# Level scores over all 64 queries, both heads' states in one product, and another order of TensorE's steps

**Profiler page.** The page is one execution under the profiler, slowest core; times in us unless marked ns, Lnnn a source line. Parts: engine busy times, 40 slices in busy tenths (PEclk is TensorE's granted clock), DMA queues, the critical chain, the costliest instruction groups (busy, mean ns, idle before and its releaser), DMA issues.

```text
span 582.6 us, 20447 instructions
## 1 busy us (share of the span) xinstructions
PE 527.2 (90%) x8921; PEld 468.2 (80%) x8921; DVE 401.0 (69%) x574; ACT 217.8 (37%) x398; POOL 47.6 (8%) x117
## 2 busy tenths in 40 slices
PE   4689897898898989799989858999999999999997
PEld 3578787797787978697673317999999999999997
DVE  2578677767695787775264249977777777777773
ACT  3135344444453444433465034232232232322322
POOL 6111111111020111110000010000000000000000
PEclk9999778859885776955999997999999999999999
DMA  7645555556564564412169990001010010100101
GB/s 123 114 108 120 119 114 135 131 119 138 113 147 100 119 138 111 113 49 65 56 220 357 386 337 1 1 8 47 0 54 0 0 54 0 54 0 0 55 1 54
DMA packets 122172, 56.26 MB, mean 97 GB/s; under 512 B 102256, under 2 KB 115568, under 8 KB 121712
## 3 DMA queue, kind: packets, MB, share of 16 engines
q1 hardware_dynamic: 122096, 55.11, 35.8%
HBM read 50.38 MB, written 4.72 MB: 95 GB/s over the span
## 4 chain that ended last, share of the span: by engine, by line
PE 81%; issue 5%; DVE 4%; DMA 4%; SPq 3%; ACT 2%; DVEq 0%; ACTq 0%
PE level_ps L476 14%; PE turn_ps L446 9%; PE y_ps L566 6%; PE level_ps L782 6%; PE level_ps L783 6%; PE y_ps L782 6%; PE level_ps L784 6%; PE y_ps L784 6%; PE y_ps L783 6%; PE y_ps L554 3%; DMA w_out_raw<-in_moe_w_out 3%; PE level_ps L505 3%; PE turn_ps L526 3%; PE turn_ps L762 2%; PE turn_ps L537 2%
## 5 line engine op out<-in xcount | busy, mean ns | idle before, releaser
L476 PEld LDWEIGHTS level_ps<-qk 48*64 48x64 f32 x3840 | 86.9, 177 | 19.4 <-issue 18.9
L476 PE MATMUL level_ps<-qk 48*64 48x32 f32 x3840 | 94.1, 255 | 6.0 <-issue 5.6
L1005 DVE TENSOR_TENSOR qk<-qk,totals 112x768 f32<-112x768 f32 x64 | 60.9, 952 | 36.2 <-PE level_ps L476 36.0
L1238 DVE TENSOR_TENSOR g_lo<-g,g_hi 128x512 fp32r<-128x512 f32 x96 | 66.5, 693 | 3.3
L446 PE MATMUL turn_ps<-ident,raw 128*112 128x128 f32 x288 | 57.6, 354 | 10.8 <-DMA raw<-in_f_logit 4.7
L782 PE MATMUL level_ps<-w_out_hi,g_hi 128*128 128x384 f32 x192 | 65.6, 342 | 0.9 <-DVE g_lo L1238 0.9
L783 PE MATMUL level_ps<-w_out_lo,g_hi 128*128 128x384 f32 x192 | 65.5, 341 | 0.0
L782 PE MATMUL y_ps<-w_out_hi,g_hi 128*128 128x384 f32 x192 | 65.3, 340 | 0.0
L784 PE MATMUL level_ps<-w_out_hi,g_lo 128*128 128x384 f32 x192 | 65.2, 340 | 0.0
L784 PE MATMUL y_ps<-w_out_hi,g_lo 128*128 128x384 f32 x192 | 64.5, 336 | 0.0
L783 PE MATMUL y_ps<-w_out_lo,g_hi 128*128 128x384 f32 x192 | 64.5, 336 | 0.0
(11 more groups left out here) (139 smaller groups left out, 782.9 us busy)
## 6 DMA issues: line engine op xcount, KB each, us to landing
w_sb<-in_moe_w SPq DMA_DIRECT2D x48, 256.0 KB, 3.7
w_first<-in_moe_w SPq DMA_DIRECT2D x4, 1536.0 KB, 7.4
raw<-in_f_logit SPq DMA_DIRECT2D x32, 144.0 KB, 3.2
raw<-in_q SPq DMA_DIRECT2D x32, 144.0 KB, 3.0
raw<-in_k SPq DMA_DIRECT2D x32, 144.0 KB, 3.0
vt<-in_v SPq DMA_DIRECT2D x32, 144.0 KB, 3.1
w_second<-in_moe_w SPq DMA_DIRECT2D x3, 1536.0 KB, 12.7
out_rows_dram<-out_rows SPq DMA_DIRECT2D x24, 192.0 KB, 1.9
```

The source lines that it names most:

```text
L476: mm = pe.matmul(ps[BK * b:BK * (b + 1), a * 512 + c * HALF:a * 512 + (c + 1) * HALF], qk[n % RING][r, 2, t0:t0 + BK], moving(r, t0), star ...
L1005: dve.tensor_tensor(x, x, t, ALU.mult).then_inc(moved[lv], 1)
L1238: dve.tensor_tensor(g_lo[ft % 4][:, :], g[ft % 2][:, :], g_hi[ft % 4][:, :].bitcast(F32), ALU.subtract).then_inc(parts_done, 1)
```

**Starting point.**

| what | value |
|---|---|
| median of 3 runs | 583.15 us (581.12 to 584.26) |
| profiled execution, its own time | 584.29 us |
| span of the profile | 582.6 us |
| PE, DVE, ACT busy over the span | 527.2, 401.0, 217.8 us |
| mean granted clock of TensorE, share of full | 0.895 |
| 60 to 100 us: PE, DVE, ACT busy; clock | 34.24, 29.77, 16.54 of 40 us; 0.77 |
| 220 to 260 us: PE, DVE, ACT busy; clock | 36.37, 30.97, 17.49 of 40 us; 0.76 |
| 300 to 330 us: PE busy; DMA share, rate | 27.83 of 30 us; 1.00, 346 GB/s |
| 400 to 583 us: PE busy; clock | 179.32 of 183 us; 1.00 |

**Computes.**

```python
f = 1.0 / (1.0 + np.exp(-f_logit))
for t in range(S):
    state = f[:, :, t, :, None] * state + np.einsum('bhd,bhe->bhde', k[:, :, t], v[:, :, t])
    y[:, :, t] = np.einsum('bhd,bhde->bhe', q[:, :, t], state)
...
logits = x @ phi                      # x: 3072 x 384, phi: 384 x 32
slot_input = softmax(logits, 0).T @ x
h = np.maximum(slot_input[e] @ w1[e], 0.0);  slot_out[e] = h @ w2[e]     # 8 experts, 384 -> 1024 -> 384
x = softmax(logits, 1) @ slot_out
...
h = x @ w_in;  g = h - np.tanh(h);  return g @ w_out                     # 384 -> 2048 -> 384
```

**Change tried.** Levels 1 and 3 to 6 take all 64 queries of a block as the moving operand, where they took the 32 that matter; the merges pick these out of the wider result. ScalarE copies the carried states of both heads into a zeroed tile, where they stand on the two diagonal blocks of a 112 x 112 matrix, and `across` makes one product for both heads of a block boundary in place of two: 11 products for 22. On TensorE level 1 comes before the transposition of the next unit's gates, and `within` before `turn_ends`. On VectorE the second merge by token comes ahead of the second move. The first weights of expert 6 are loaded after the last `across`, since the states' tiles now stand where they go; those of expert 7 go, piece by piece, where the last pieces went. The placement of tiles and the merges on ScalarE are cut from the diff.

```diff
@@ -99,15 +99,19 @@
+    states = at("states", [P, NB - 1, R], F32, region_c - 2 * expert_bytes + 3 * state_bytes)
...
@@ -340,23 +342,27 @@
                              phi[h * D:(h + 1) * D, :]).then_inc(consts_loaded, 16)
             for u in range(2):
                 load_values(u)
-            early = (E - 1) * 2 * KC
+            early = (E - 2) * 2 * KC
             for n in range(UNITS):
                 turn_loads(n, range(early)[3 * (n - 1):3 * n] if n else [])
             sp.wait_ge(gates_turned, UNITS)
             sp.wait_ge(queries_turned, UNITS)
             sp.wait_ge(keys_turned, UNITS)
-            load_w1([early])
+            late = early + 2 * KC
+            load_w1([late])
             sp.wait_ge(scored[3], UNITS)
-            load_w1([early + 1])
+            load_w1([late + 1])
             sp.wait_ge(scored[4], UNITS)
-            load_w1([early + 2])
+            load_w1([late + 2])
             sp.wait_ge(scored[5], UNITS)
-            load_w1([early + 3])
+            load_w1([late + 3])
             sp.wait_ge(scored[6], UNITS)
-            load_w1([early + 4])
+            load_w1([late + 4])
             sp.wait_ge(own_done, UNITS)
-            load_w1([early + 5])
+            load_w1([late + 5])
+            for b in range(2):
+                sp.wait_ge(y_done[b], UNITS)
+            load_w1(range(early, late))
 
             for j in range(EG):
                 sp.wait_ge(x_turned, (j + 1) * NC)
@@ -432,6 +438,8 @@
             for n in range(UNITS):
                 for lv in range(3, LEVELS + 2):
                     products(n, lv)
+                if n == 0:
+                    pool.memset(states[:], 0.0).then_inc(states_cleared, 1)
 
             for n in range(FF // 512):
                 pool.wait_ge(w_slots_split[0], n + 1)
@@ -467,13 +475,13 @@
 
             def level(n, lv, moving):
 
-                ps, cols = level_bank(n), HALF
+                ps = level_bank(n)
                 for c in range(NC):
                     for b in range(2):
                         t0 = c * CH + b * BK
                         for a in range(2):
                             r = slice(HP * a, HP * a + D)
-                            mm = pe.matmul(ps[BK * b:BK * (b + 1), a * 512 + c * HALF:a * 512 + (c + 1) * HALF],
+                            mm = pe.matmul(ps[BK * b:BK * (b + 1), a * 512 + c * BK:a * 512 + (c + 1) * BK],
                                            qk[n % RING][r, 2, t0:t0 + BK], moving(r, t0), start=True, stop=True)
                 mm.then_inc(scored[lv], 1)
 
@@ -484,10 +492,7 @@
                 if n >= 2:
                     pe.wait_ge(merged[LEVELS], n - 1)
 
-                def even(r, t0):
-                    return qk[n % RING][r, 0, t0:t0 + BK].rearrange("p (m two h) -> p m two h", two=2, h=2)[:, :, 0, :]
-
-                level(n, 1, even)
+                level(n, 1, lambda r, t0: qk[n % RING][r, 0, t0:t0 + BK])
 
             def level_2(n):
 
@@ -508,12 +513,7 @@
             def level_n(n, lv):
                 pe.wait_ge(moved[lv - 1], n + 1)
                 pe.wait_ge(merged[lv - 1], n + 1)
-                h = 1 << (lv - 1)
-
-                def second(r, t0):
-                    return qk[n % RING][r, 1, t0:t0 + BK].rearrange("p (m two h) -> p m two h", two=2, h=h)[:, :, 1, :]
-
-                level(n, lv, second)
+                level(n, lv, lambda r, t0: qk[n % RING][r, 1, t0:t0 + BK])
 
             def turn_ends(n):
 
@@ -557,14 +557,13 @@
                 mm.then_inc(within_done, 1)
 
             def across(n):
-                pe.wait_ge(states_made, n + 1)
+
+                pe.wait_ge(states_set, n + 1)
                 pe.wait_ge(within_done, n + 1)
                 for t in range(1, NB):
                     c, b = t // 2, t % 2
-                    for a in range(2):
-                        r = slice(HP * a, HP * a + D)
-                        mm = pe.matmul(y_at(c, b, a), state[r, :, t - 1], qk[n % RING][r, 1, t * BK:(t + 1) * BK],
-                                       start=False, stop=True, skip_group_check=True)
+                    mm = pe.matmul(y_ps[b][0:R, c * BK:(c + 1) * BK], states[0:R, t - 1, :],
+                                   qk[n % RING][0:R, 1, t * BK:(t + 1) * BK], start=False, stop=True, skip_group_check=True)
                     if t >= NB - 2:
                         mm.then_inc(y_done[b], 1)
 
@@ -594,13 +593,13 @@
             pe.wait_ge(consts_made, 2)
             pe.wait_ge(pads_made, 3)
             for n in range(-1, UNITS + 1):
+                if there(n):
+                    level_1(n)
                 if there(n + 1):
                     turn_gates(n + 1)
-                if there(n):
-                    level_1(n)
                 if there(n - 2):
+                    within(n - 2)
                     turn_ends(n - 2)
-                    within(n - 2)
                 if there(n - 1):
                     level_n(n - 1, 4)
                 if there(n - 2):
@@ -837,6 +836,19 @@
                                        turn_ps[0:R, b * 512:b * 512 + m * D].rearrange("p (c d) -> p d c", d=D), ACT.Copy)
                 x.then_inc(own_kept, 1)
 
+            def take_states(n):
+
+                act.wait_ge(states_made, n + 1)
+                if n:
+                    act.wait_ge(y_done[0], n)
+                    act.wait_ge(y_done[1], n)
+                else:
+                    act.wait_ge(states_cleared, 1)
+                for a in range(2):
+                    r = slice(HP * a, HP * a + D)
+                    x = act.activation(states[r, :, r], state[r, :, :].rearrange("p d t -> p t d"), ACT.Copy)
+                x.then_inc(states_set, 1)
+
             def spread_decays(n):
 
                 act.wait_ge(totals_made, n * TOTALS + TOTALS)
@@ -859,9 +871,9 @@
                 for b in range(2):
                     for i in range(2):
                         r = slice(BK * b + HALF * i, BK * b + HALF * i + 16)
-                        src = level_bank(n)[r, :].rearrange("p (a x) -> p a x", a=2)[:, :, 0:LC]
+                        src = level_bank(n)[r, :].rearrange("p (a x) -> p a x", a=2)[:, :, 0:2 * LC]
                         x = act.activation(scores[n % 2][r, :, :, HALF * i + 16:HALF * (i + 1)],
-                                           src.rearrange("p a (c i t) -> p a c i t", c=NC, i=2)[:, :, :, i, :], ACT.Copy)
+                                           src.rearrange("p a (c x t) -> p a c x t", c=NC, x=4)[:, :, :, 2 * i + 1, :], ACT.Copy)
                 x.then_inc(merged[5], 1)
 
             def merge_32(n):
@@ -905,6 +919,7 @@
             take_ends(UNITS - 1)
             take_own(UNITS - 1)
             take_x([0])
+            take_states(UNITS - 1)
             take_x([2])
             take_y(UNITS - 1)
             act.activation(small[0:1, 8:9], one[0:1, 0:1], ACT.Exp)
@@ -1043,9 +1058,15 @@
                         dve.wait_ge(within_done, n - 1)
                 if n == 0:
                     dve.wait_ge(masks_made, MASK_STEPS * (odd + 1))
-                dst = scores[n % 2][:, :, :, :].rearrange("p a c (m two) -> p a (c m) two", two=2)[:, :, :, odd]
-                msk = masks[:, odd, :].bitcast(U32).unsqueeze(1).to_broadcast([P, 2, LC])
-                dve.copy_predicated(dst, msk, banks_at(n, 0)).then_inc(merged_odd if odd else merged_even, 1)
+                if odd:
+                    dst = scores[n % 2][:, :, :, :].rearrange("p a c (m two) -> p a (c m) two", two=2)[:, :, :, 1]
+                    msk = masks[:, 1, :].bitcast(U32).unsqueeze(1).to_broadcast([P, 2, LC])
+                    dve.copy_predicated(dst, msk, banks_at(n, 0, LC)).then_inc(merged_odd, 1)
+                else:
+                    dst = scores[n % 2][:, :, :, :].rearrange("p a c (m i j) -> p a (c m) i j", i=2, j=2)[:, :, :, :, 0]
+                    msk = masks[:, 0, :].bitcast(U32).rearrange("p (m i) -> p m i", i=2)
+                    src = banks_at(n, 0, 2 * LC).rearrange("p a (m j i) -> p a m j i", j=2, i=2)[:, :, :, 0, :]
+                    dve.copy_predicated(dst, msk.unsqueeze(1).to_broadcast([P, 2, LC // 2, 2]), src).then_inc(merged_even, 1)
 
             def merge(n, lv):
                 dve.wait_ge(scored[lv], n + 1)
@@ -1058,7 +1079,10 @@
                     dve.wait_ge(masks_made, MASK_STEPS * (lv + 1))
                 h = 1 << (lv - 1)
                 dst = scores[n % 2][:, :, :, :].rearrange("p a c (n two h) -> p a (c n) two h", two=2, h=h)[:, :, :, 1, :]
-                src = banks_at(n, level_columns(lv)).rearrange("p a (m h) -> p a m h", h=h)
+                if lv == 2:
+                    src = banks_at(n, LC, LC).rearrange("p a (m h) -> p a m h", h=h)
+                else:
+                    src = banks_at(n, 0, 2 * LC).rearrange("p a (m two h) -> p a m two h", two=2, h=h)[:, :, :, 1, :]
                 msk = masks[:, lv, :].bitcast(U32).rearrange("p (m h) -> p m h", h=h)
```

(31 more changed lines are left out.)

**Forecast.** The prediction took TensorE to bound the attention, the first 290 us. 11 us saved and 8 us added gave 3 us saved; with order and late weights, 583 - 3 - 4 + 2 = 578 us, range 562 to 594 us.

**After the run.** New time over old: 1.029, so slower.

The changed kernel took 601.34 us (median of 10 runs), the kernel before 583.71 us (median of 10). The ratio is 1.029, with a 95% interval of 1.025 to 1.034: slower by 2.9%. The profiled execution took 599.59 us with a span of 597.9 us. A ratio leaves out executions over 1.5% above the fastest of their kernel, so it can differ a little from the ratio of the medians.

A forecast was written before the change was run, and what follows sets the result against it.

The forecast's parts named there:

- 11 us saved: In the attention's products across: 352 wide records take 27 us where 704 narrow ones took 38.6 us.
- The stated upper bound of 100 ns: Products across: at most half of a transposition's 200 ns for each wide record, 35 us for all 352.
- The copy takes 1.3 us, 0.7 us past the start, partly hidden: ScalarE's states copy between scan and products across: 1.3 us, 0.7 us past their earlier start; other TensorE work hides part.
- Doubling the columns costs 8 us: Five of six levels on TensorE: twice the columns cost about 2 ns a record, 8 us in all.
- The new order takes up 4 us: Order of steps in the attention: it takes up waits, such as level 2's 7.0 us on the merge; 4 us gained.
- The late weights add 2 us: Before the mixture: the late weights of one expert, 1.5 MB, add 2 us of loading.
- The way to slower that had been named: Attention: each level over 0.2 us dearer per unit, copy delaying each unit 0.7 us, 597 us; slower had chance 0.27.

**Why the prediction was wrong.**

The forecast was 578 us, and the kernel took 601.3 us. Two steps of it failed on the way across the blocks. It booked 11 us saved by half the products, and their busy time grew by 20.3 us; and it put the copy of the states at nothing in its sum, where TensorE waited 13.9 us for it. The table puts the parts of the change together; each ratio is to the kernel before, and each clock is that of one profiled execution.

| parts of the change in the kernel | ratio | clock, 60 to 260 us |
|---|---|---|
| none | 1 | 0.76 |
| wider levels | 0.978 | 0.95 |
| order and late weights | 0.986 | 0.80 |
| order, late weights, wider levels | 0.982 | 0.93 |
| the same, with copy and narrow products from it | 0.989 | 0.84 |
| the same, with wide products and no copy | 0.977 | 0.89 |
| all (copy and wide products) | 1.029 | 0.80 |
| order, late weights, copy and wide products; levels of 32 columns | 1.088 | 0.74 |

**The main cause.** The new way across the blocks (ScalarE copies the carried states, and then one product with 112 x 112 weights serves both heads) makes the kernel slower: with it alone undone the changed kernel took 569.1 us in place of 601.3 us. TensorE waited 13.9 us for the copy before the products, and the 352 records were busy for 58.9 us, where 704 narrow ones (48 x 48 weights, one product a head) had taken 38.6 us in the kernel before. It takes both halves. With the copy and narrow products the kernel took 573.7 us, with wide products and no copy (and a tile of zeros in its place) 570.1 us. Busy time of these products and TensorE's idle time before them add up to 38.8 us with both halves undone, 46.5 us with the copy alone, 46.2 us with the wide products alone and 73.0 us with both: the 34.2 us between the first and the last come close to the 32.2 us between the two kernels. Two limits go with this. The narrow products behind the copy read contiguous weights and were cheaper than those of before (32.2 us for 38.6 us), so some of the copy's own cost may hide in that run. The run without the copy also multiplies zeros and frees the scan of a wait; what these two do to its time and clock was not tried.

Why the two halves together cost more than their sum is shown in part. In the sample unit of the trace TensorE waited 1.84 us, the granted clock went from 1.00 to 0.52 (the lower level is 1.2 GHz), and the 22 records took 4.25 us, or 193 ns each, where they take 2.38 us, or 108 ns, at full clock. All 8 waits of over 0.7 us in that trace stood before products of 3.83 to 4.37 us; of the 8 units with a shorter wait or none, 5 took 2.38 us. So the wait mostly comes just ahead of a step that takes nearly twice as long at the lower clock. That the wait itself lowers the clock is not shown. In one of the 8 the clock had fallen before the wait (0.57 in the 3 us ahead of the one at 62 us), 3 units were at the low clock without a long wait, and with the copy and narrow products 4 of 9 such waits were followed by products at or near their time at full clock. The Trainium skill, "TensorE: Matmul & The Clock Gate", Part 1, says that the gate is set by how busy the engine has been recently. The sample unit agrees with it, with 0.56 us of work in the 2.4 us before the fall; the clock over longer stretches does not follow TensorE's busy share (with the wider levels alone, 162.0 of 200 us at 0.95, where the kernel before had 178.6 us at 0.76).

**"11 us saved" by half the products: wrong in sign.** The forecast took 27 us for the 352 wide records, 77 ns each. A record measured 167 ns on average (58.9 us over 352), 108 ns at full clock and up to 199 ns at the lower one. The stated upper bound of 100 ns was already broken at full clock. It had been made by halving the time of a transposition, whose moving columns are twice those of the products; but the 112 columns of weights stay, and the load side was busy for 56.2 of the 58.9 us. The Trainium skill, "TensorE: Matmul & The Clock Gate", "LDWEIGHTS (loading the stationary operand)", gives a load's time as proportional to the columns of weights, 93 ns for 112 columns by its formula, an estimate; the trace's 108 ns a record at full clock is 16% above that. The forecast also used one price for both clocks. For the narrow products of before that is nearly right (2.27 us a unit at full clock and 2.58 us at the lower one), for the wide ones it is not (2.38 and 4.37 us).

**"The copy takes 1.3 us, 0.7 us past the start, partly hidden": too small, and left out of the sum.** The forecast added 583 - 3 - 4 + 2, with no term for the copy, though its own 0.7 us in 16 units make 11 us. The copy took 2.3 us a unit (1142 ns for 528 elements on average); the forecast had taken the price of a copy of another layout, 0.60 us for 480 elements. This one transposes the tile, reading at a step of 44 bytes; whether that made it dear was not tried. ScalarE is not the bottleneck, but the copy stands in the chain from scan to products, and TensorE waited 13.9 us for it.

**"Doubling the columns costs 8 us": wrong in sign, and the largest miss after the first.** The time per 48 records was nearly the same (0.93 us for 0.90 us at full clock, 1.53 us for 1.51 us at the lower one), and level 2 in the kernel before, with its 64 columns, took 0.94 us at full clock: 0.8 ns a record at full clock by these rows, so most of the 2 ns that the forecast read off the means came from the mix of clocks. With the levels alone changed the kernel took 571.7 us, ratio 0.978, some 13 us less, and the clock from 60 to 260 us was 0.95 for 0.76. In the changed kernel the wider levels hide part of the loss: put back to 32 columns, it took 629.6 us. The forecast treated the mean clock as given and did not ask what the change would do to it. Why wider operands bring more of the full clock, the runs do not settle. A greater busy share is not what they show: it fell from 178.6 to 162.0 us of 200, as the same work takes less time at full clock.

**"The new order takes up 4 us": right in direction.** Order and late weights alone gave a ratio of 0.986, some 8 us. On top of the wider levels they gave nothing that can be measured (0.982 with them, 0.978 without). **"The late weights add 2 us": not seen at that size.** The forecast gave no working for it, and no run shows it. From the start of the last products across to that of the slot sums' product there were 17.5 us both before (290.35 to 307.80) and with order and late weights alone (276.18 to 293.64). Further on TensorE waited 2.70 us for an expert's weights in place of 1.82 us; but with the wider levels alone, and no late weights, that wait was 2.84 us.

**The way to slower that had been named** was wider levels that cost more and a copy that delays each unit by 0.7 us, 597 us in all. Its second half is part of what happened; its first half is the opposite of it. That 597 us lies near the 601.3 us measured is luck.

**What to carry to other kernels.**

Fewer matrix products are not less TensorE time: price a product by its weights and its layout as well as by its moving columns, and at both clocks. From full to half clock the narrow products with weights in steps lost 14% here, the same products with contiguous weights 81%, and the wide ones 84%. Before a step is put between a scan and the product that needs it, look at what TensorE has to do meanwhile; a wait there is paid twice where the clock falls for what follows. And where a trace shows the lower clock in the bottleneck's stretch, treat the clock as an outcome of the change: test each part alone, as here one part gained 2% and another lost 5%.

**What the runs showed of the hardware that was not expected.**

- Twice the moving columns were almost free: 48 records of a level took 0.93 us with 64 contiguous columns and 0.90 us with 32 taken in steps, at full clock. In the kernel before, level 2 took 0.94 us with 64 columns in steps.
- The layout of small weights counts at full clock: 44 records of narrow products took 1.43 us with weights read from the copied, contiguous tile and 2.24 to 2.28 us with weights at a step of 44 bytes; at the lower clock both took 2.6 us (2.59 and 2.58). The Trainium skill, "SBUF — State Buffer", in its section "Door 1: The DMA port swizzle", says that consecutive accesses within one line of 16 bytes run at full bandwidth and that each new line costs; the rows at full clock agree with it.
- Two 48 x 48 products on the diagonal tiles, with contiguous weights, took 1.43 us a unit where one 112 x 112 product for both took 2.38 us, both at full clock: joining two independent small products into one block-diagonal product lost 0.95 us a unit by itself, though against narrow products with weights in steps (2.27 us) it lost only 0.1 us.
- What a group pays for half clock differs widely: 44 narrow records with weights in steps lost 14% (2.27 to 2.58 us), 44 with contiguous weights 81% (1.43 to 2.59 us), and the 22 wide ones 84% (2.38 to 4.37 us).
